# Cross and read products of a chunked recurrence: per head in two row tiles instead of block-diagonal over a pair of heads

## Chip, core and metric

One core of a Trainium2 chip runs the whole program. The metric is the device time in microseconds. The kernel before takes 1144.99 us, the median of three runs (1140.64 to 1148.37).

## What is computed

An attention recurrence over 768 tokens, for 4 batches x 8 heads of width 40, and then two gated feed-forward layers on the 3072 resulting rows of 320:

```
y[t]  = r[t] @ state
Sa    = state @ a[t]
state = state * w[t] - outer(Sa, b[t]) + outer(v[t], k[t])

x = y as (3072, 320)
x = ((x @ w1) * (x @ w2)) @ w3 @ w_out
x = relu(x @ w_in)**2 @ w_out2
```

## The kernel before

The recurrence is cut into windows of C = 64 tokens. There are WINDOWS = 24 of them: window n covers chunk n // 2 of one half of the batches, so that two windows in a row belong to different states. In a window X = 8 pairs of heads are worked on side by side. Head q = 0 of a pair lives in partitions 0 to 39, head q = 1 in 64 to 103 (`half_rows(q, D)`, with D = 40; `kept(q)` gives 0 to 63 and 64 to 103; E = 104).

A window goes through these steps on TensorE, each a group of small fp32 matmuls:

- `turn_w`, `turn_ar`, `turn_bk` (lines 602, 613, 622) transpose the loaded w, a with r, and b with k, so that the width lies along the partitions. VectorE makes the running product `decay` (L1121) and its reciprocal `undecay` (L1128), scales a into `azk` (`scale_a`, L1139) and b, k into `bkT` (`scale_bk`, L1146). ScalarE copies r into `rbd` (`copy_r`, L928).
- `cross` (L628) multiplies `bkT` of a pair (104 rows, 128 columns, the stationary side) with `azk` of the pair (104 rows, 2 x 64 columns, moving). It gives the scores of b and k against a, for both heads in one matmul. That is only right because `azk` is block-diagonal: head 0's rows are zero in head 1's columns and the other way round.
- `copy_blocks` on ScalarE (L935, L939) and `mask_ak` on VectorE (L1154, L1158) take the diagonal 32 x 32 blocks into `diag`, the off-diagonal one into `n10`, and the masked scores against k back into `azk`, into the very places that were zero. `fill_lanes` (L1167) turns `diag` into `blk`, and GpSimd (`invert`, L574 to L584) solves the unit triangular blocks, 62 dependent steps for a window.
- `turn_rows` (L637), `make_z` (L655, which uses both parts of `azk`), `make_u0`, `make_x1`, `make_u1` (L663, L683) solve for u.
- `turn_uv` (L699) transposes u and v into `uvT`, `add_state` (L707) makes the new state, `make_read` (L716) multiplies `uvT` of a pair (104 rows, 128 columns, stationary) with the block-diagonal `rbd` (104 rows, 2 x 64 columns, moving), `mask_read` (L1199) masks it into `ruv`, and `make_y` (L727, L731) sums the two parts of y. `turn_state` (L740) transposes the state.

All of these write one PSUM tensor `both` of two banks, `first` (columns 0 to 511) and `second` (512 to 1023). For cross and read, pair x has columns 128 x to 128 x + 127, head 0 in the first 64 of them: `by_pair` is this view, and both heads of four pairs share a bank.

The places of `azk` that `mask_ak` overwrote have to be zero again before `scale_a` and `cross` use the buffer two windows later. GpSimd does this in `clear(n)` (L565, L567), after `make_z` of window n (semaphore `z_made`) and after its own solution of window n; `azk_cleared` tells `scale_a` and the next `invert`. At the start GpSimd also clears the buffers in the list `clears` (L304, L558).

Between the groups TensorE takes pieces of the feed-forward layers. Every engine has a generator (`beside`, advanced by `next(beside)`, line 867 on TensorE) that is called at the same places of the window, 15 times in a window. The first 63 pieces turn w3 and multiply it with w_out (L777, L788), the later ones are `into_hidden` (L754, 512 moving columns), `fold` (L803) and `project` (L818, 320 moving columns). The order is written out by hand; nothing is scheduled by a planner.

Of the kernel before, what the change touches and what calls it, by code (L numbers as in the profile page):

```python
# [12 lines left out]
class Inputs:  # L13


    def __init__(self, nc, ctx, r, k, v, w, a, b):
        B, H, S, D = r.shape
        self.C, self.PAIRS, DP = 64, B // 2 * H // 2, 64

        def sb(name, shape):  # L20
            return ctx.enter_context(nc.sbuf_tensor(name, shape, F32))

        def sem(name):
            return ctx.enter_context(nc.semaphore(name))

        P, X, C = 128, self.PAIRS, self.C
        self.w_raw = sb("w_raw", [P, X, 2, DP])
        self.ar_raw = sb("ar_raw", [P, X, 2, DP])
        self.bk_raw = sb("bk_raw", [P, X, 2, DP])
        self.uv = [sb(f"uv{h}", [P, X, 2, DP]) for h in range(2)]  # L30
        self.zv = [sb(f"zv{h}", [P, X, 2, D]) for h in range(2)]
        self.azk = [sb(f"azk{h}", [P, X, 2, C]) for h in range(2)]
        self.rbd = [sb(f"rbd{h}", [P, X, 2, C]) for h in range(2)]
        self.sT = [sb(f"sT{h}", [P, X, D]) for h in range(2)]
        self.st = [sb(f"st{h}", [P, X, D]) for h in range(2)]
        self.zeros = sb("zeros", [P, C])
# [42 lines left out]
def attention_with_experts(nc, xT_dram, inputs, w1, w2, w3, w_out, w_in, w_out2, out):  # L79
# [4 lines left out]
    E = DP + D  # L84
# [30 lines left out]
    with ExitStack() as ctx:  # L115
# [7 lines left out]
        azk, rbd, sT, st, zeros = inputs.azk, inputs.rbd, inputs.sT, inputs.st, inputs.zeros  # L123
# [14 lines left out]
        invT = sb("invT", [P, X, BLK])  # L138
        x_row = sb("x_row", [P, X, D])
        uvT = sb("uvT", [P, X, 2 * C])  # L140
        ruv = sb("ruv", [P, X, 2, C])
        state_tmp = sb("state_tmp", [P, X, D])
        y_out = [sb(f"y_out{h}", [P, X, C]) for h in range(2)]
        ident = sb("ident", [P, P])
# [38 lines left out]
        solve, azk_cleared = sem("solve"), sem("azk_cleared")  # L183
        y_stored = [sem(f"y_stored{h}") for h in range(2)]

        filled = [sem(f"moe_filled{x}") for x in range(6)]
# [21 lines left out]

        def by_pair(rows=slice(0, P)):
            return both[rows].rearrange("s (x q t) -> s x q t", x=X, q=2)  # L210

        def by_head(bank, rows, cols=D):
            return bank[rows, 0:X * cols].rearrange("t (x d) -> t x d", x=X)
# [87 lines left out]
                eng.wait_ge(fold_stored[x], 64 * len(range(x, FT, RING)))  # L301


        clears = [azk[0], rbd[0], azk[1], rbd[1], *zv, *sT, *st]  # L304

        def split_w(at):

# [237 lines left out]
        def _(pool):  # L545
# [13 lines left out]
            pool.wait_ge(unit_turned, 1)  # L559
            STEPS = 2 * (BLK - 1)  # L560

            def clear(n):
                pool.wait_ge(z_made, n + 1)
                pool.wait_ge(solve, (STEPS + 1) * (n + 1))
                nc.gpsimd.memset(azk[n % 2][DP:P, :, 0, :], 0.0).then_inc(azk_cleared, 1)  # L565
                pool.wait_ge(azk_cleared, 2 * n + 1)
                nc.gpsimd.memset(azk[n % 2][0:DP, :, 1, :], 0.0).then_inc(azk_cleared, 1)  # L567

            def invert(n):
                at = (STEPS + 1) * n  # L570
                x, mine = blk[n % 2], inv[n % 2]
                wait(pool, inverse_turned, n - 1)
                wait(pool, azk_cleared, 2 * n)
                nc.gpsimd.tensor_copy(mine[:], inv_unit[:]).then_inc(solve, 1)  # L574
                pool.wait_ge(lanes_filled, n + 1)
                for j in range(BLK - 1, 0, -1):
                    lo = j // 4
                    tmp = inv_tmp[:, 0:j, lo:X]
                    pool.wait_ge(solve, at + 1)
                    nc.gpsimd.tensor_tensor(tmp, x[:, j, 0:j].unsqueeze(2).broadcast_to([P, j, X - lo]),  # L580
                                            mine[:, j:j + 1, lo:X].broadcast_to([P, j, X - lo]),
                                            ALU.mult).then_inc(solve, 1)
                    pool.wait_ge(solve, at + 2)
                    nc.gpsimd.tensor_tensor(mine[:, 0:j, lo:X], mine[:, 0:j, lo:X], tmp, ALU.add).then_inc(solve, 1)  # L584
                    at += 2

            invert(0)
            for n in range(WINDOWS):
                clear(n)
                if n + 1 < WINDOWS:  # L590
                    invert(n + 1)

        @block.tensor
        def _(pe):
# [30 lines left out]
            def cross(n):  # L625
                pe.wait_ge(scaled_bk, n + 1)
                for x in range(X):
                    last = nc.tensor.matmul(both[:, x * P:(x + 1) * P], bkT[0:E, x].rearrange("e z s -> e (z s)"),  # L628
                                            azk[n % 2][0:E, x].rearrange("e q t -> e (q t)"), start=True, stop=True)
                last.then_inc(crossed, 1)  # L630

            def turn_rows(n):
# [78 lines left out]
            def make_read(n):  # L711
                pe.wait_ge(uvT_copied, n + 1)
                if n + 2 < WINDOWS:
                    pe.wait_ge(state_summed, n + 1)
                for x in range(X):
                    last = nc.tensor.matmul(both[:, x * P:(x + 1) * P], uvT[0:E, x, :],  # L716
                                            rbd[n % 2][0:E, x].rearrange("e q t -> e (q t)"), start=True, stop=True)
                last.then_inc(read_made, 1)

            def make_y(n):  # L720
                half = n % 2
                pe.wait_ge(masked_ruv, n + 1)
                wait(pe, st_copied, n - 1)
                for x in range(X):
                    for q in range(2):
                        rows = half_rows(q, D)
                        nc.tensor.matmul(first[rows, x * C:(x + 1) * C], st[half][rows, x, :], rbd[half][rows, x, q, :],  # L727
                                         start=x == 0, stop=False, skip_group_check=True)
                for x in range(X):
                    for q in range(2):  # L730
                        last = nc.tensor.matmul(first[half_rows(q, D), x * C:(x + 1) * C], bk_row[half][:, x, q, :],  # L731
                                                ruv[:, x, q, :], start=False, stop=True, skip_group_check=True)
                last.then_inc(y_made, 1)

            def turn_state(n):
# [184 lines left out]
        def _(act):  # L920
            def copy_r(n):
                act.wait_ge(turned_ar, n + 1)
                if n < 2:
                    act.wait_ge(cleared, 2 * n + 2)
                wait(act, y_made, n - 1)
                for step, q in enumerate((1, 0)):
                    wait(act, scaled_a, (2 * n + 1) * step)
                    nc.scalar.copy(rbd[n % 2][kept(q), :, q, :], by_pair(kept(q))[:, :, 1, :]).then_inc(r_apart, 1)  # L928

            def copy_blocks(n):  # L930
                act.wait_ge(crossed, n + 1)
                wait(act, lanes_filled, n)
                for at in range(2):
                    rows = slice(BLK * at, BLK * (at + 1))
                    nc.scalar.copy(diag[rows], by_pair(rows)[:, :, 0, BLK * at:BLK * (at + 1)])  # L935
                for q in range(2):
                    lo = DP * q
                    wait(act, masked_ak, (2 * n + 1) * q)
                    nc.scalar.copy(n10[n % 2][lo:lo + BLK], by_pair(slice(lo, lo + BLK))[:, :, q, BLK:C]).then_inc(  # L939
                        blocks_copied, 1)  # L940

            def copy_rows(n):
# [174 lines left out]
        def _(dve):  # L1117
# [12 lines left out]
            def scale_a(n):  # L1130
                dve.wait_ge(turned_ar, n + 1)
                dve.wait_ge(decayed, n + 1)
                if n < 2:
                    dve.wait_ge(cleared, 2 * n + 1)
                wait(dve, azk_cleared, 2 * (n - 1))
                for q in range(2):
                    rows = kept(q)
                    wait(dve, r_apart, (2 * n + 1) * q)
# [11 lines left out]
            def mask_ak(n):  # L1150
                dve.wait_ge(crossed, n + 1)
                for at in range(2):
                    rows = slice(DP + BLK * at, DP + BLK * (at + 1))
                    nc.vector.tensor_copy(diag[rows], by_pair(rows)[:, :, 1, BLK * at:BLK * (at + 1)])  # L1154
                for q in range(2):
                    rows = half_rows(1 - q)
                    wait(dve, blocks_copied, (2 * n + 1) * q)
                    nc.vector.tensor_tensor(azk[n % 2][rows, :, q, :], by_pair(rows)[:, :, q, :],  # L1158
                                            above[rows].unsqueeze(1).broadcast_to([C, X, C]),
                                            ALU.mult).then_inc(masked_ak, 1)  # L1160

# [34 lines left out]

            def mask_read(n):
                dve.wait_ge(read_made, n + 1)
                nc.vector.tensor_tensor(ruv[:].rearrange("s x q t -> s (x q) t"),  # L1199
                                        both[:].rearrange("s (y t) -> s y t", t=C),  # L1200
                                        above[:].unsqueeze(1).broadcast_to([P, 2 * X, C]),
                                        ALU.mult).then_inc(masked_ruv, 1)
# [193 lines left out]
```

## Time and profile before

| | |
|---|---|
| median of three runs | 1144.99 us |
| profiled execution | 1147.82 us |
| its span, first to last instruction | 1145.3 us |
| PE busy (matmuls) | 1066.2 us, 93%, 11056 instructions |
| PE weight loads busy | 904.7 us, 79% |
| DVE busy | 634.8 us, 55% |
| POOL busy | 553.3 us, 48% |
| ACT busy | 410.3 us, 36% |
| mean granted TensorE clock | 0.972 |

Busy time on PE is the time in which at least one matmul is under way; their durations overlap, since the next one starts before the last has left the array. What a matmul costs in a dense stretch is therefore read from the distance of the starts: the length of a group in the timeline, less the duration of its last matmul, over the number of matmuls less one. PEld is the weight load that stands before every matmul, which overlaps with the matmuls. An fp32 matmul of the program is two instructions of each kind in the trace. A line like `104*128 104x128 f32` names rows and columns of the array in use, and then the operand: 104 partitions of 128 elements.

### The profile page before, as it was taken

To read this page: it belongs to the slowest core of one execution; us is meant where nothing else is said; L and a number is where in the kernel's file an instruction comes from. 1 tells how busy PE (TensorE), PEld (TensorE's weight loads), DVE (VectorE), ACT (ScalarE), POOL (GpSimd) and SP (SyncE) were. 2 spreads that over 40 slices of the span, in tenths; PEclk is the share of its full clock that TensorE was granted. 3 is DMA by queue.
4 is the path that set the end of the run, shared out by engine and by line. 5 is a ranking of instruction groups with operands and counts; after the bars stand their busy time and mean duration, and the time that the engine had idled before them with its cause. 6 is when DMAs were issued, how large, how long until landed. Compare 5 with 4: busy or idle time off the path is not lost.

```text
span 1145.3 us, 27871 instructions
## 1 busy us (share of the span) xinstructions
PE 1066.2 (93%) x11056; PEld 904.7 (79%) x11056; DVE 634.8 (55%) x986; ACT 410.3 (36%) x763; POOL 553.3 (48%) x1579
## 2 busy tenths in 40 slices
PE   4688775899998999999999999999999999999998
PEld 4466655787787888888888889888888888887897
DVE  5344444566876755666655666555666556333343
ACT  2233322333543433444333433333444333333232
POOL 4746544726557436557535656634755653700000
PEclk9898986899999999999999999999999999999999
DMA  9342436574676864655755566565458554447552
GB/s 185 69 110 66 97 69 161 164 200 117 184 179 220 234 156 137 152 137 155 204 146 129 139 164 167 163 169 134 130 155 180 178 138 122 123 137 243 167 173 80
DMA packets 269120, 172.74 MB, mean 151 GB/s; under 512 B 201408, under 2 KB 231104, under 8 KB 268992
## 3 DMA queue, kind: packets, MB, share of 16 engines
q1 hardware_dynamic: 268992, 170.97, 57.1%
q8 instruction: 88, 1.44, 0.6%
q14 instruction: 40, 0.33, 0.1%
HBM read 144.18 MB, written 26.74 MB: 149 GB/s over the span
## 4 chain that ended last, share of the span: by engine, by line
PE 82%; DVE 6%; issue 4%; ACT 2%; DMA 2%; SPq 2%; POOL 2%; DVEq 0%; ACTq 0%
PE moe_bank L754 29%; PE moe_bank L818 13%; PE moe_bank L803 9%; PE both L716 4%; PE both L628 4%; PE moe_bank L788 3%; PE both L663 3%; PE both L655 2%; PE both L731 2%; PE both L727 2%; PE both L699 2%; PE both L637 2%; PE both L613 1%; PE both L707 1%; PE both L622 1%
## 5 line engine op out<-in xcount | busy, mean ns | idle before, releaser
L580 POOL TENSOR_TENSOR inv_tmp<-blk,inv 128x60 f32<-128x60 f32 (+24 forms) x744 | 242.5, 326 | 272.0 <-DVE blk L1167 215.5
L584 POOL TENSOR_TENSOR inv<-inv,inv_tmp 128x60 f32<-128x60 f32 (+24 forms) x744 | 265.0, 356 | 58.3
L818 PE MATMUL moe_bank<-v_ring,h_hi 128*128 128x320 f32 x768 | 178.1, 319 | 0.0
L754 PE MATMUL moe_bank<-xT_hi,w_ring 128*128 128x512 f32 x480 | 134.0, 409 | 10.4 <-DVE xT_lo L1250 10.4
L1245 DVE TENSOR_TENSOR hidden<-left 128x512 f32<-128x512 f32 x96 | 67.5, 703 | 128.9 <-ACT left L1011 128.9
L754 PE MATMUL moe_bank<-x2T_hi,w_ring 128*128 128x512 f32 x480 | 132.9, 406 | 0.0
L818 PEld LDWEIGHTS moe_bank<-v_ring,h_hi 128*128 128x128 f32 x768 | 127.4, 189 | 3.3
L1233 DVE TENSOR_TENSOR h_lo<-hidden,h_hi 128x512 fp32r<-128x512 f32 x144 | 99.2, 689 | 47.1 <-ACT h_hi L999 46.6
L818 PE MATMUL moe_bank<-v_ring,h_lo 128*128 128x320 f32 x384 | 119.3, 311 | 0.0
L1011 ACT ACTIVATE left<-moe_bank 128x512 f32<-128x512 f32 x96 | 57.3, 597 | 172.0 <-PE moe_bank L754 100.4
L999 ACT CAST h_hi<-hidden 128x512 fp32r<-128x512 f32 x144 | 89.4, 621 | 77.2 <-DVE hidden L1241 38.2
L754 PEld LDWEIGHTS moe_bank<-xT_hi,w_ring 128*128 128x128 f32 x480 | 85.2, 190 | 27.0 <-issue 8.8
L754 PEld LDWEIGHTS moe_bank<-x2T_hi,w_ring 128*128 128x128 f32 x480 | 84.1, 188 | 15.0 <-ACT x2T_hi L1044 0.2
L803 PE MATMUL moe_bank<-h_hi,v_ring 128*128 128x512 f32 x288 | 93.4, 405 | 0.0
L1128 DVE RECIPROCAL undecay<-decay 104x256 f32<-104x256 f32 x48 | 83.5, 1743 | 0.2
L754 PE MATMUL moe_bank<-xT_lo,w_ring 128*128 128x512 f32 x288 | 81.9, 393 | 0.0
L754 PE MATMUL moe_bank<-x2T_lo,w_ring 128*128 128x512 f32 x288 | 81.2, 390 | 0.0
L1241 DVE TENSOR_TENSOR hidden<-left,moe_bank 128x512 f32<-128x512 f32 x48 | 32.8, 683 | 77.0 <-PE moe_bank L754 77.0
L818 PEld LDWEIGHTS moe_bank<-v_ring,h_lo 128*128 128x128 f32 x384 | 72.7, 189 | 0.0
L954 ACT COPY uv<-both 32x320 f32<-32x320 f32 x96 | 40.0, 417 | 85.1 <-PE both L663 83.8
L565 POOL MEMSET azk<- 64x512 f32 x24 | 12.5, 522 | 111.2 <-PE both L655 111.0
L754 PEld LDWEIGHTS moe_bank<-xT_lo,w_ring 128*128 128x128 f32 x288 | 54.5, 189 | 12.2
(98 smaller groups left out, 1658.0 us busy)
## 6 DMA issues: line engine op xcount, KB each, us to landing
w_ring<-gate_rows SPq DMA_DIRECT2D x40, 640.0 KB, 4.5
w_ring<-win_rows SPq DMA_DIRECT2D x40, 640.0 KB, 4.0
v_ring<-wout_rows SPq DMA_DIRECT2D x80, 320.0 KB, 2.9
v_ring<-fold_rows SPq DMA_DIRECT2D x48, 384.0 KB, 4.3
gate_rows<-w_ring SPq DMA_DIRECT2D x8, 640.0 KB, 3.4
win_rows<-w_ring SPq DMA_DIRECT2D x8, 640.0 KB, 4.1
wout_rows<-v_ring SPq DMA_DIRECT2D x16, 320.0 KB, 2.9
stage<-in_moe_w SPq DMA_DIRECT2D x8, 512.0 KB, 5.3
```

Of the source, the lines that this page charges most:

```text
L580: nc.gpsimd.tensor_tensor(tmp, x[:, j, 0:j].unsqueeze(2).broadcast_to([P, j, X - lo]), mine[:, j:j + 1, lo:X].broadcast_to([P, j, X - lo]) ...
L584: nc.gpsimd.tensor_tensor(mine[:, 0:j, lo:X], mine[:, 0:j, lo:X], tmp, ALU.add).then_inc(solve, 1)
L628: last = nc.tensor.matmul(both[:, x * P:(x + 1) * P], bkT[0:E, x].rearrange("e z s -> e (z s)"), azk[n % 2][0:E, x].rearrange("e q t -> e ...
L716: last = nc.tensor.matmul(both[:, x * P:(x + 1) * P], uvT[0:E, x, :], rbd[n % 2][0:E, x].rearrange("e q t -> e (q t)"), start=True, stop=True)
L754: last = nc.tensor.matmul(bank(use)[:], w, x, start=n == 0, stop=n == len(terms) - 1)
L803: last = nc.tensor.matmul(bank(f"x{m}")[:], weights[:, lo:lo + P], h[at % RING][:], start=f == 0 and n == 0, stop=f == FT - 1 and n == 2)
L818: last = nc.tensor.matmul(bank(f"o{s}")[:, 0:M], h[at % RING][:, s * P:(s + 1) * P], weights[:, rest * M:(rest + 1) * M], start=f == 0 and ...
L999: nc.scalar.copy(h_hi[at % RING][:], hidden[x % 2][:]).then_inc(hi_made, 1)
L1011: drain(nc.scalar.activation(left[x % 2][:], bank(use)[:], ACT.Relu), use)
L1128: nc.vector.reciprocal(undecay[0:E, xs], decay[n % 3][0:E, xs, 1:C + 1]).then_inc(undecayed, 1)
L1233: nc.vector.tensor_tensor(h_lo[at % RING][:], hidden[x % 2][:], h_hi[at % RING][:].bitcast(F32), ALU.subtract).then_inc(lo_made, 1)
L1245: nc.vector.tensor_tensor(hidden[x % 2][:], left[x % 2][:], left[x % 2][:], ALU.mult).then_inc(squared, 1)
```

## The change

`cross` and `make_read` no longer take both heads in one matmul. Each head has its own: 40 rows (partitions 0 to 39 or 64 to 103, thus two row tiles), the same 128 stationary columns, 64 moving columns. Head 0 of all pairs writes the bank `first`, head 1 the bank `second` (`by_half(q)`). The moving operand no longer has to be block-diagonal, so `rbd` becomes `rT` of half the size, which `make_y` reads too, and `clear` with its two memsets a window and the semaphore `azk_cleared` are gone, with four of the clears at the start. `ruv` is laid out with the head outermost, as the banks are. `scale_a` waits for `z_made` of the window two before, and the second masking of `mask_ak` no longer waits for `blocks_copied`, since ScalarE reads the other bank there.

```diff
@@ buffers @@
-        self.rbd = [sb(f"rbd{h}", [P, X, 2, C]) for h in range(2)]
+        self.rT = [sb(f"rT{h}", [P, X, C]) for h in range(2)]
...
-        ruv = sb("ruv", [P, X, 2, C])
+        ruv = sb("ruv", [P, 2, X, C])
...
+        def by_half(q, rows=slice(0, P)):
+            return (first, second)[q][rows].rearrange("s (x t) -> s x t", x=X)
...
-        clears = [azk[0], rbd[0], azk[1], rbd[1], *zv, *sT, *st]
+        clears = [*zv, *sT, *st]
@@ gpsimd @@
-            def clear(n):
-                pool.wait_ge(z_made, n + 1)
-                pool.wait_ge(solve, (STEPS + 1) * (n + 1))
-                nc.gpsimd.memset(azk[n % 2][DP:P, :, 0, :], 0.0).then_inc(azk_cleared, 1)
-                pool.wait_ge(azk_cleared, 2 * n + 1)
-                nc.gpsimd.memset(azk[n % 2][0:DP, :, 1, :], 0.0).then_inc(azk_cleared, 1)
...
-                wait(pool, azk_cleared, 2 * n)
...
-            for n in range(WINDOWS):
-                clear(n)
-                if n + 1 < WINDOWS:
-                    invert(n + 1)
+            for n in range(1, WINDOWS):
+                invert(n)
@@ tensor @@
                 for x in range(X):
-                    last = nc.tensor.matmul(both[:, x * P:(x + 1) * P], bkT[0:E, x].rearrange("e z s -> e (z s)"),
-                                            azk[n % 2][0:E, x].rearrange("e q t -> e (q t)"), start=True, stop=True)
+                    for q in range(2):
+                        rows = half_rows(q, D)
+                        last = nc.tensor.matmul(by_half(q)[:, x, :], bkT[rows, x].rearrange("e z s -> e (z s)"),
+                                                azk[n % 2][rows, x, q, :], start=True, stop=True)
...
                 for x in range(X):
-                    last = nc.tensor.matmul(both[:, x * P:(x + 1) * P], uvT[0:E, x, :],
-                                            rbd[n % 2][0:E, x].rearrange("e q t -> e (q t)"), start=True, stop=True)
+                    for q in range(2):
+                        rows = half_rows(q, D)
+                        last = nc.tensor.matmul(by_half(q)[:, x, :], uvT[rows, x, :], rT[n % 2][rows, x, :],
+                                                start=True, stop=True)
@@ scalar @@
-                if n < 2:
-                    act.wait_ge(cleared, 2 * n + 2)
...
-                    nc.scalar.copy(rbd[n % 2][kept(q), :, q, :], by_pair(kept(q))[:, :, 1, :]).then_inc(r_apart, 1)
+                    nc.scalar.copy(rT[n % 2][kept(q)], by_pair(kept(q))[:, :, 1, :]).then_inc(r_apart, 1)
@@ vector @@
-                wait(dve, azk_cleared, 2 * (n - 1))
+                wait(dve, z_made, n - 1)
...
-                    wait(dve, blocks_copied, (2 * n + 1) * q)
-                    nc.vector.tensor_tensor(azk[n % 2][rows, :, q, :], by_pair(rows)[:, :, q, :],
+                    nc.vector.tensor_tensor(azk[n % 2][rows, :, q, :], by_half(q, rows),
```

The instructions of TensorE around the read of a later window, in program order. Names are output<-inputs, the numbers are columns of the stationary and of the moving side, and a program's matmul counts once here. Before:

```order
L707 MATMUL both<-uv,bk_row 40x40 x15
...
L803 MATMUL moe_bank<-h_lo,v_ring 128x512
L716 MATMUL both<-rbd,uvT 128x128 [waits state_summed,uvT_copied]
L716 MATMUL both<-rbd,uvT 128x128 x7
L754 MATMUL moe_bank<-xT_hi,w_ring 128x512 [waits moe_drained0,w_loaded3]
```

With the change, at the same place:

```order
L703 MATMUL both<-uv,bk_row 40x40 x15
...
L801 MATMUL moe_bank<-h_lo,v_ring 128x512
L714 MATMUL both<-rT,uvT 128x64 [waits state_summed,uvT_copied]
L714 MATMUL both<-rT,uvT 128x64 x15
L752 MATMUL moe_bank<-xT_hi,w_ring 128x512 [waits moe_drained0,w_loaded3]
```

Eight matmuls of 128x128 have become sixteen of 128x64; what stands around them and what they wait for is the same.

On GpSimd, between the solution of window 0 and that of window 1, before:

```order
L580 TENSOR_TENSOR inv_tmp<-blk,inv 128x8 [waits solve]
L584 TENSOR_TENSOR inv<-inv,inv_tmp 128x8 [waits solve]
L565 MEMSET azk 64x8x64 [waits solve,z_made]
L567 MEMSET azk 64x8x64 [waits azk_cleared]
L574 COPY inv<-inv_unit 128x256 [waits azk_cleared]
L580 TENSOR_TENSOR inv_tmp<-blk,inv 128x31 [waits solve,lanes_filled]
```

With the change:

```order
L576 TENSOR_TENSOR inv_tmp<-blk,inv 128x8 [waits solve]
L580 TENSOR_TENSOR inv<-inv,inv_tmp 128x8 [waits solve]
L570 COPY inv<-inv_unit 128x256
L576 TENSOR_TENSOR inv_tmp<-blk,inv 128x31 [waits solve,lanes_filled]
L580 TENSOR_TENSOR inv<-inv,inv_tmp 128x31 [waits solve]
```

The two memsets and the wait for z are gone, and the next solution follows on the last.

## Rows read from the trace of the kernel before

**Rows 1.** Table of windows: stretch, its length, busy us of each engine.

```profile
core 0: us, PE busy (x) PEld busy (x) DVE busy (x) ACT busy (x) POOL busy (x), PEclk, DMA share, GB/s
0.00:200.00 200.00, 140.39 (x1624) 115.16 (x1624) 95.65 (x159) 53.57 (x110) 106.97 (x349) 0.88 0.51 108
400.00:1000.00 600.00, 598.74 (x6546) 509.96 (x6541) 355.08 (x539) 225.23 (x419) 335.55 (x940) 1.00 0.59 151
```

**Rows 2.** The page's part 4: shares of the chain that ended last.

```profile
PE 82%; DVE 6%; issue 4%; ACT 2%; DMA 2%; SPq 2%; POOL 2%; DVEq 0%; ACTq 0%
PE moe_bank L754 29%; PE moe_bank L818 13%; PE moe_bank L803 9%; PE both L716 4%; PE both L628 4%; PE moe_bank L788 3%; PE both L663 3%; PE both L655 2%; PE both L731 2%; PE both L727 2%; PE both L699 2%; PE both L637 2%; PE both L613 1%; PE both L707 1%; PE both L622 1%
```

**Rows 3.** The chain in order of time, window 0: start, us, what.

```profile
21.29 1.94 DVE blk L1167
```

**Rows 4.** Groups by line and form: busy us, mean ns, idle before.

```profile
L628 PE MATMUL both<-azk,bkT 104*128 104x128 f32 x384 | 52.4, 294 | 6.6 <-DVE bkT L1146 6.3
L716 PE MATMUL both<-rbd,uvT 104*128 104x128 f32 x384 | 48.7, 282 | 1.7 <-DVE state_tmp L1188 1.7
```

**Rows 5.** Timeline of TensorE from 500 to 536 us: start us, us, what.

```profile
500.07 1.13 PE L655 MATMUL both<-zv,azk 128*64 128x40 f32 x32
501.13 0.56 PE L818 MATMUL moe_bank<-v_ring,h_hi 128*128 128x320 f32 x2
...
505.71 1.95 PE L628 MATMUL both<-azk,bkT 104*128 104x128 f32 x16
507.41 0.55 PE L818 MATMUL moe_bank<-v_ring,h_hi 128*128 128x320 f32 x2
507.94 0.46 PE L818 MATMUL moe_bank<-v_ring,h_hi 128*128 128x320 f32 x2
508.24 0.31 PE L818 MATMUL moe_bank<-v_ring,h_lo 128*128 128x320 f32 x1
...
518.82 0.31 PE L818 MATMUL moe_bank<-v_ring,h_lo 128*128 128x320 f32 x1
519.06 0.65 PE L602 MATMUL both<-ident,w_raw 64*104 64x64 f32 x8
...
531.34 1.09 PE L727 MATMUL both<-rbd,st 40*40 40x64 f32 x32
...
535.45 0.81 PE L740 MATMUL both<-ident,sT 40*40 40x40 f32 x32
```

**Rows 6.** Lines of TensorE, 400 to 960 us: duration ns min/median/max, first and last start.

```profile
L628 PEld LDWEIGHTS both<-azk,bkT x208: 186/192/192, 421.6 to 923.1; 104*128 104x128 f32 x104
L628 PE MATMUL both<-azk,bkT x208: 272/275/377, 421.8 to 923.2; 104*128 104x128 f32 x104
...
L655 PEld LDWEIGHTS both<-zv,azk x448: 132/138/138, 415.9 to 959.6; 128*64 128x64 f32 x75, 104*64 104x64 f32 x75
L655 PE MATMUL both<-zv,azk x448: 222/229/251, 415.9 to 959.6; 128*64 128x40 f32 x75, 104*64 104x40 f32 x75
...
L727 PE MATMUL both<-rbd,st x448: 216/216/247, 406.0 to 949.2; 40*40 40x64 f32 x150
...
L740 PE MATMUL both<-ident,sT x448: 203/203/227, 410.1 to 953.2; 40*40 40x40 f32 x150
...
L637 PEld LDWEIGHTS both<-ident,bkT x104: 137/140/143, 430.0 to 930.5; 104*128 104x128 f32 x104
...
L602 PE MATMUL both<-ident,w_raw x104: 216/216/263, 435.6 to 935.8; 64*104 64x64 f32 x104
```

**Rows 7.** Groups by line on POOL, whole span.

```profile
L580 POOL TENSOR_TENSOR inv_tmp<-blk,inv 128x60 f32<-128x60 f32 (+24 forms) x744 | 242.5, 326 | 272.0 <-DVE blk L1167 215.5
L565 POOL MEMSET azk<- 64x512 f32 x24 | 12.5, 522 | 111.2 <-PE both L655 111.0
L558 POOL MEMSET azk<- 128x1024 f32 x2 | 1.9, 951 | 0.1
```

**Rows 8.** Timeline of VectorE in window 0.

```profile
19.96 1.41 DVE L1158 TENSOR_TENSOR azk<-both,above 64x512 f32<-64x512 f32 x2
```

More of the change, by code:

```diff
@@ L122, in attention_with_experts @@
         w_raw, ar_raw, bk_raw, uv, zv = inputs.w_raw, inputs.ar_raw, inputs.bk_raw, inputs.uv, inputs.zv
-        azk, rbd, sT, st, zeros = inputs.azk, inputs.rbd, inputs.sT, inputs.st, inputs.zeros
+        azk, rT, sT, st, zeros = inputs.azk, inputs.rT, inputs.sT, inputs.st, inputs.zeros
         loaded_w, loaded_ar, loaded_bk = inputs.loaded_w, inputs.loaded_ar, inputs.loaded_bk
@@ L182, in attention_with_experts @@
             sem("u1_copied"), sem("uvT_copied"), sem("state_placed"), sem("st_copied"))
-        solve, azk_cleared = sem("solve"), sem("azk_cleared")
+        solve = sem("solve")
         y_stored = [sem(f"y_stored{h}") for h in range(2)]
@@ L726, in make_y @@
                         rows = half_rows(q, D)
-                        nc.tensor.matmul(first[rows, x * C:(x + 1) * C], st[half][rows, x, :], rbd[half][rows, x, q, :],
+                        nc.tensor.matmul(first[rows, x * C:(x + 1) * C], st[half][rows, x, :], rT[half][rows, x, :],
                                          start=x == 0, stop=False, skip_group_check=True)
@@ L731, in make_y @@
                         last = nc.tensor.matmul(first[half_rows(q, D), x * C:(x + 1) * C], bk_row[half][:, x, q, :],
-                                                ruv[:, x, q, :], start=False, stop=True, skip_group_check=True)
+                                                ruv[:, q, x, :], start=False, stop=True, skip_group_check=True)
                 last.then_inc(y_made, 1)
@@ L934, in copy_blocks @@
                     rows = slice(BLK * at, BLK * (at + 1))
-                    nc.scalar.copy(diag[rows], by_pair(rows)[:, :, 0, BLK * at:BLK * (at + 1)])
+                    nc.scalar.copy(diag[rows], by_half(0, rows)[:, :, BLK * at:BLK * (at + 1)])
                 for q in range(2):
@@ L938, in copy_blocks @@
                     wait(act, masked_ak, (2 * n + 1) * q)
-                    nc.scalar.copy(n10[n % 2][lo:lo + BLK], by_pair(slice(lo, lo + BLK))[:, :, q, BLK:C]).then_inc(
+                    nc.scalar.copy(n10[n % 2][lo:lo + BLK], by_half(q, slice(lo, lo + BLK))[:, :, BLK:C]).then_inc(
                         blocks_copied, 1)
@@ L1153, in mask_ak @@
                     rows = slice(DP + BLK * at, DP + BLK * (at + 1))
-                    nc.vector.tensor_copy(diag[rows], by_pair(rows)[:, :, 1, BLK * at:BLK * (at + 1)])
+                    nc.vector.tensor_copy(diag[rows], by_half(1, rows)[:, :, BLK * at:BLK * (at + 1)])
                 for q in range(2):
                     rows = half_rows(1 - q)
-                    wait(dve, blocks_copied, (2 * n + 1) * q)
-                    nc.vector.tensor_tensor(azk[n % 2][rows, :, q, :], by_pair(rows)[:, :, q, :],
+                    nc.vector.tensor_tensor(azk[n % 2][rows, :, q, :], by_half(q, rows),
                                             above[rows].unsqueeze(1).broadcast_to([C, X, C]),
@@ L1198, in mask_read @@
                 dve.wait_ge(read_made, n + 1)
-                nc.vector.tensor_tensor(ruv[:].rearrange("s x q t -> s (x q) t"),
+                nc.vector.tensor_tensor(ruv[:].rearrange("s q x t -> s (q x) t"),
                                         both[:].rearrange("s (y t) -> s y t", t=C),
```

2 lines of the change are left out of this document (removed).

## The prediction

> **What bounds the kernel now.** Start with the table of windows [rows 1]. From 400 to 1000 us TensorE's matmuls are busy 598.74 us of 600, at granted clock 1.00; before 200 us it is 140.39 of 200. The chain of waits [rows 2] says the same: 82% of the span is PE. So from there on, and at the latest from 400 us, the time is the length of TensorE's own program, and whatever a product gets longer or shorter is paid or gained in full. In the first 200 us TensorE has holes, but the windows' work is one long dependence, in which the maskings and copies behind the cross product (L628) and the read (L716) wait for its last matmul; both lines are on the chain with 4% of the span each [rows 2]. All 24 cross and 24 read products count, 48 in all.
>
> Next, what one product costs. The groups by line [rows 4] show 384 matmuls for L628: 24 windows x 8 pairs x 2, since an fp32 matmul of the program is two instructions with a weight load each. L716 is the same. In the timeline [rows 5] the cross is 16 instructions in 1.95 us, the last of which takes 0.275 us [rows 6]: (1.95 - 0.275) / 15 = 0.112 us from start to start, 16 x 0.112 = 1.79 us a product.
>
> **The change on TensorE.** Sixteen matmuls of the program replace eight, so 32 instructions of 40 rows x 128 weight columns with 64 moving columns replace 16 of 104 rows x 128 with 128. The two heads use rows 0 to 39 and 64 to 103. Two terms decide: the time from pair to pair (one instruction for each head), and the price of going into the tiled form and out of it.
>
> The pair first. No row of before has two row tiles with all 128 columns; neighbours bound it. The y product L727 has 40 rows, 40 weight columns and 64 moving ones: (1.09 - 0.216) / 31 = 28 ns a start, 56 ns a pair [rows 5, 6]. This is the low end: 16 x 0.056 = 0.90 us a product. It has the new moving size, but 40 weight columns, not 128. The weight loads say more [rows 6]: medians of 138 ns for 64 columns and 192 for 128, so (192 - 138) / 64 = 0.84 ns for each further column. Where the moving side is small this shows in the spacing. With 40 moving columns each, L740 with 40 weight columns makes a pair in 2 x (0.81 - 0.203) / 31 = 39 ns, L655 with 64 in 2 x (1.13 - 0.229) / 31 = 58 ns: 0.8 ns for each further weight column. So the weight load sets the pair of L655. From there, 58 + 64 x 0.84 = 112 ns for 128 columns, which is what the untiled cross has per instruction. I take 112 ns a pair: the change halves the moving side and leaves the 128 weight columns, and each row tile still loads 16 times one after the other. Sixteen pairs are 1.79 us, as before: no gain. The high end is two tiles whose loads don't overlap: 224 ns, 3.58 us a product. Against it: one after the other, two loads of 40 columns would need 2 x 40 x 0.84 = 67 ns a pair in L740 (which has the heads in rows 0 to 39 and 64 to 103, as here), and it takes 39; two of 64 columns would need 107 in L655, and it takes 58. But those tiles differ in their columns; the new ones fill the same 128 columns from other rows, and that no row shows.
>
> The page "TensorEngine Tiling (Array Packing)" of the Trainium skill, section "Theoretical Speedup", promises up to twice the speed for a contraction of 64 or less; that would halve the product, and it is the first rival below. Its page "TensorE: Matmul & The Clock Gate", section "LDWEIGHTS", says that the load's time follows the number of columns and not of rows. In the trace the load grows with the columns (138 to 192 ns, rows 6); whether rows matter no pair of rows tells alone. By that rule nothing is gained.
>
> Now the price of the tiled form [rows 5]. Going in: after L818's last matmul at 518.82 the tiled L602 starts 0.24 us later, where L818's own step is 0.15 (507.94 to 508.24 for two): +0.09. Note that L602, with 64 rows, is already a row tile. Coming out: L655 starts at 500.07, the next L818 at 501.13, 1.06 us, of which 31 starts x 0.029 = 0.90 are its own: 0.16 left. The cross: 505.71 to 507.41, 1.70 less 15 x 0.112 = 1.68: 0.02 left. +0.14.  The first pair of a tiled group is somewhat longer than the others; I put 0.03 to 0.05 for it. Sum: 0.09 + 0.14 + 0.04 = 0.27 us a product. Bounds: nothing (if the entries vanish in other waits), and 0.35 with both ends read one step of rounding worse.
>
> Sum: 48 x (1.79 + 0.27 - 1.79) = +13.0 us. Cross and read of the slow-clock stretches (granted clock 0.88 over the first 200 us, rows 1) pay up to double for it, about +1.
>
> **The other parts.** POOL loses 48 clearing memsets of azk, 0.52 us each, 25 us in all, and four of the start memsets at 0.95 [rows 7]. It waits 215.5 us for the lanes and 111 us for z [rows 7]: nobody waited for L565, and the removed work was hidden. Only window 0's inversion is on the chain, and there no memset stands right ahead of it: the start's clears are four memsets of 0.95 us [rows 7] and six smaller ones, under 8 us in all, while the lanes are filled by L1167 at 21.29 + 1.94 = 23.2 us [rows 3]. Worth 0; at most the 1.04 us once, if window 1's inversion were late. VectorE: the second masking no longer waits for ScalarE's blocks. In window 0 the two maskings take 1.41 us from 19.96 [rows 8], so 0.70 each, without a gap worth counting, so that wait was free. Copies and maskings read the same number of elements, only from contiguous rows of one bank: bound by 0 and by 0.1 us each, off TensorE's limit after 400 us. scale_a now waits for z two windows back, long done. No DMA moves. Worth 0 together, -1 us at best.
>
> The profiled execution took 1147.82 us with a span of 1145.3, 2.5 around it, and stands 2.8 over the median of 1144.99. The difference carries over: 1145 + 13 + 1 = 1159 us.
>
> **Rivals.**
> (a) The pair goes at the moving side's pace. For it: L727's 56 ns a pair with the same rows and moving columns, and L602, 64 rows x 104 weight columns, whose 8 matmuls take (0.65 - 0.216) / 7 = 62 ns each [rows 5, 6], so 104 columns can be loaded in that time. Against it: L602 is a transpose, whose loads are shorter in general (140 ns for 128 columns in L637 against 192, rows 6), and L740, in 40 rows, keeps to the slope. Time: 48 x (0.90 + 0.27 - 1.79) = -30 us, 1115 us.
> (b) The loads of the two row tiles go one after the other, since both fill the same columns: the pair is 224 ns, 48 x (3.58 + 0.27 - 1.79) = +99 us, 1244 us. This decides from the point where a second tile's load starts only when the first has ended. Against it, L740 and L655.
> (c) No change: the entries are partly hidden by waits for VectorE (L628 waited 6.3 us for bkT in all, rows 4) and the freed POOL and VectorE give the rest back: 1145 to 1150.
> The other side of my forecast is (a): one mechanism, in the weight load of a 64-row tile, at 16 pairs x 56 ns saved for 48 products, against 13 us of entries; it wins as soon as a pair takes less than 112 - 270 / 16 = 95 ns.
>
> **How the numbers follow.** Forecast 1159 us, own range 1151 to 1165: 0.68. Rival (a) 0.15, (b) 0.09, (c) 0.08. A difference of 1% (11.4 us) is about the least that a measurement of this kernel tells from none. The forecast's +14 is just over it: I split it 0.38 slower, 0.30 same. Slower 0.38 + 0.09 = 0.47; same 0.30 + 0.08 = 0.38; faster 0.15. The range has to take in (a) to leave out no more than 0.2: 1114 to 1170. The likeliest case's own range is 1151 to 1165.
>
> **What would show it.** In the timeline after, the cross is 32 instructions in some 2.0 us: pairs 112 ns apart, weight loads 192 ns long, then 0.16 to the next matmul. If the pair is 56 ns (1.1 us for the group), (a) holds; if the loads of the two heads stand a full load apart and the group takes 3.8 us, (b). In the groups by line, L628 and L716 stay near 52 and 49 us busy with 768 matmuls each. POOL loses L565 and L567 with their wait for z. The forecast is wrong if TensorE's busy time between 400 and 1000 us falls clearly under 598 us, or if the cross gets shorter than 1.95 us.

## The result, and the profile after

The changed kernel takes 1164.22 us, the median of four runs (1157.51 to 1166.51), against 1143.74 us before. The ratio is 1.0166 with a 95% interval of 1.0109 to 1.0223. Measured again beside the experiments it was 1160.39 us against 1145.03, ratio 1.0141 (1.0104 to 1.0179). So the change costs 15 to 20 us. The prediction was 1159 us, 14 us more than before.

The profiled execution took 1157.51 us, its span is 1155.0. The table of windows, as in [rows 1]:

```profile
core 0: us, PE busy (x) PEld busy (x) DVE busy (x) ACT busy (x) POOL busy (x), PEclk, DMA share, GB/s
0.00:200.00 200.00, 144.78 (x1784) 117.53 (x1784) 97.71 (x161) 55.28 (x111) 99.94 (x336) 0.89 0.52 112
400.00:1000.00 600.00, 598.92 (x6947) 502.70 (x6941) 351.56 (x533) 222.70 (x414) 312.96 (x892) 1.00 0.58 149
```

TensorE is still busy for the whole stretch from 400 to 1000 us (598.92 us of 600), so the kernel is longer because TensorE's program is longer. The granted clock is 1.00 there, as before.

The groups by line of the two products, which answer to [rows 4]:

```profile
L624 PE MATMUL both<-azk,bkT 40*128 40x64 f32 x768 | 53.1, 293 | 6.2 <-DVE bkT L1140 5.9
L714 PE MATMUL both<-rT,uvT 40*128 40x64 f32 x768 | 49.7, 281 | 1.7 <-DVE state_tmp L1181 1.7
```

Twice the instructions, and nearly the same busy time: 53.1 us against 52.4 for the cross, 49.7 against 48.7 for the read. Halving the moving side and laying the heads side by side has bought nothing. The 1.7 us more here are also not the whole loss, since busy time doesn't show the gaps on either side of a group. For those one has to read the timeline of TensorE (start us, us, what), as in [rows 5]; here are two cross products of the steady stretch with what follows each:

```profile
507.52 2.00 PE L624 MATMUL both<-azk,bkT 40*128 40x64 f32 x32
509.45 0.56 PE L816 MATMUL moe_bank<-v_ring,h_hi 128*128 128x320 f32 x2
...
548.65 0.31 PE L816 MATMUL moe_bank<-v_ring,h_lo 128*128 128x320 f32 x1
548.89 2.00 PE L624 MATMUL both<-azk,bkT 40*128 40x64 f32 x32
550.82 0.56 PE L816 MATMUL moe_bank<-v_ring,h_hi 128*128 128x320 f32 x2
551.37 0.45 PE L816 MATMUL moe_bank<-v_ring,h_hi 128*128 128x320 f32 x2
```

And the durations of the cross's weight loads and matmuls in ns (min/median/max), which answer to [rows 6]:

```profile
L624 PEld LDWEIGHTS both<-azk,bkT x416: 182/188/188, 422.5 to 931.4; 40*128 40x128 f32 x139
L624 PE MATMUL both<-azk,bkT x416: 272/272/320, 422.5 to 931.4; 40*128 40x64 f32 x139
```

A group's 32 matmuls take (2.00 - 0.272) / 31 = 56 ns from start to start on average, 112 ns from pair to pair, as forecast. Then step through the second example with the kernel before at hand [rows 5]:

- going in: 548.65 to 548.89 is 0.24 us from L816's last matmul, where a step of that line is 0.15: +0.09;
- the group, first start to last: 2.00 - 0.27 = 1.73 against 1.95 - 0.275 = 1.675: +0.055;
- coming out: 548.89 to 550.82 is 1.93, less 1.73: 0.20 left, where the untiled cross had 0.03: +0.17;
- the first three steps of L816: 550.82 to 551.37 is 0.55, before 507.41 to 507.94 was 0.53: +0.02.

The sum is +0.335 us a product, 48 x 0.335 = 16 us. Some products cost less. Where the cross waits for VectorE's bkT anyway, going in is hidden behind that wait. In both kernels one such wait, in the window near 465 us, looks like this on TensorE, first before and then after:

```profile
463.89 0.85 PE L754 MATMUL moe_bank<-x2T_lo,w_ring 128*128 128x512 f32 x3
464.81 2.05 PE L628 MATMUL both<-azk,bkT 104*128 104x128 f32 x16
```

```profile
465.14 0.84 PE L752 MATMUL moe_bank<-x2T_lo,w_ring 128*128 128x512 f32 x3
466.06 2.00 PE L624 MATMUL both<-azk,bkT 40*128 40x64 f32 x32
```

The first row of each holds three matmuls that start some 0.23 us apart, so the next group could begin 0.69 us after it; both crosses begin 0.92 us after it, with and without a tiled form to go into. The group itself gains too: behind the wait the untiled cross lasts 2.05 us, 0.10 more than at 505.71 [rows 5], and the tiled one 2.00 as elsewhere. So such a product costs 0.335 - 0.09 - 0.10 = 0.145 us more than before. The waits of TensorE say how often bkT held the cross up (us in total, times, longest), before and then after:

```profile
PE both L628 <- DVE bkT L1146: 6.3, 6, 1.7
PE both L624 <- DVE bkT L1140: 5.9, 5, 1.7
```

Five or six times, at 0.19 us each: about 1 us of the 16 is not paid and 15 us remain. The repeated measurement gives 1160.39 - 1145.03 = 15.4.

The same price can be read over a long stretch. From the first matmul of one cross to the last matmul of the cross twelve windows later, the view of the line has 422.5 to 931.4 us, and before 421.8 to 923.2 [rows 6]: 508.9 against 501.4, 7.5 us for 24 products and one group, 0.31 a product at a granted clock of 1.00 in both. Of the first 400 us the profiles don't show this. There the 20 products of the first ten windows would cost 20 x 0.335 = 6.7 us, but the changed kernel's cross begins only 0.7 us later (422.5 against 421.8), and in the profile of e6_after_again 3.7 us later (425.5). That part holds the waits and the stretches at the lower clock, which differ from one execution to the next, and of the kernel before one execution was profiled. So the price in full is shown for the products after 400 us; that those of the first 400 us pay it too is taken over from the sum of 48, which fits the measured 15.4.

GpSimd's groups, as in [rows 7]:

```profile
L576 POOL TENSOR_TENSOR inv_tmp<-blk,inv 128x60 f32<-128x60 f32 (+24 forms) x744 | 239.2, 322 | 427.5 <-DVE blk L1160 370.9
L580 POOL TENSOR_TENSOR inv<-inv,inv_tmp 128x60 f32<-128x60 f32 (+24 forms) x744 | 269.5, 362 | 58.3
```

The memsets are gone, and the wait for the lanes has grown from 215.5 to 370.9 us: GpSimd was given time that it only waits away.

### The profile page after: what moved, and what is told of

Read it like the earlier page. It is cut to its first block, busy times and chain, and to the rows that moved or that the text cites. A ratio compares the mean times of both kernels' runs of the same rounds, so it can differ in the third digit from the quotient of the medians.

```text
span 1155.0 us, 29307 instructions
## 1 busy us (share of the span) xinstructions
PE 1084.1 (94%) x11824; PEld 909.8 (79%) x11824; DVE 634.7 (55%) x986; ACT 410.4 (36%) x763; POOL 520.6 (45%) x1527
## 4 chain that ended last, share of the span: by engine, by line
PE 65%; DVE 2%; issue 1%; DMA 1%; SPq 1%; ACT 0%; DVEq 0%; ACTq 0%
PE moe_bank L752 25%; PE moe_bank L816 13%; PE moe_bank L801 8%; PE both L714 3%; PE both L624 3%; PE both L659 2%; PE both L651 2%; PE both L729 1%; PE both L725 1%; PE both L695 1%; PE both L607 1%; PE both L703 1%; PE both L679 1%; PE both L633 1%; PE both L738 1%
## 5 line engine op out<-in xcount | busy, mean ns | idle before, releaser
L576 POOL TENSOR_TENSOR inv_tmp<-blk,inv 128x60 f32<-128x60 f32 (+24 forms) x744 | 239.2, 322 | 427.5 <-DVE blk L1160 370.9
L580 POOL TENSOR_TENSOR inv<-inv,inv_tmp 128x60 f32<-128x60 f32 (+24 forms) x744 | 269.5, 362 | 58.3
L816 PE MATMUL moe_bank<-v_ring,h_hi 128*128 128x320 f32 x768 | 179.1, 320 | 0.0
L816 PEld LDWEIGHTS moe_bank<-v_ring,h_hi 128*128 128x128 f32 x768 | 127.8, 190 | 4.8
L816 PE MATMUL moe_bank<-v_ring,h_lo 128*128 128x320 f32 x384 | 119.8, 312 | 0.0
L816 PEld LDWEIGHTS moe_bank<-v_ring,h_lo 128*128 128x128 f32 x384 | 73.0, 190 | 0.0
L752 PEld LDWEIGHTS moe_bank<-x2T_lo,w_ring 128*128 128x128 f32 x288 | 54.1, 188 | 12.5 <-DVE x2T_lo L1267 0.2
```

The lines of the kernel that those rows point to most:

```text
L752: last = nc.tensor.matmul(bank(use)[:], w, x, start=n == 0, stop=n == len(terms) - 1)
L816: last = nc.tensor.matmul(bank(f"o{s}")[:, 0:M], h[at % RING][:, s * P:(s + 1) * P], weights[:, rest * M:(rest + 1) * M], start=f == 0 and ...
```

## Experiments

The forecast rested on one claim: the weight load of 128 columns sets the step (called L here). The 112 ns after the change don't prove it by themselves. Two row tiles whose moving sides of 56 ns took turns would look the same. The first two experiments part these readings.

### The same halves without row tiles (e1_untiled64)

```diff
                 for x in range(X):
-                    last = nc.tensor.matmul(both[:, x * P:(x + 1) * P], bkT[0:E, x].rearrange("e z s -> e (z s)"),
-                                            azk[n % 2][0:E, x].rearrange("e q t -> e (q t)"), start=True, stop=True)
+                    for q in range(2):
+                        last = nc.tensor.matmul(both[:, x * P + q * C:x * P + (q + 1) * C],
+                                                bkT[0:E, x].rearrange("e z s -> e (z s)"),
+                                                azk[n % 2][0:E, x, q, :], start=True, stop=True)
```

This is the kernel before; the read is cut in the same way.

> The kernel before, with each cross and read matmul cut in two along its moving side only: still 104 rows and the block-diagonal operand, 128 weight columns, 64 moving columns for each head, no row tiles. 32 instructions a product instead of 16. Theory L (the weight load of 128 columns sets the step of 112 ns, whatever the moving side): steps of 112 ns, 32 x 0.112 = 3.58 us a product, no price of going into and out of a tiled form (0.03 us to the next matmul as before), so 48 x 1.79 = +86 us over before, about 1230 us. Theory M (the moving side sets the step, 56 ns for 64 columns, and in the changed kernel the two row tiles only took turns): steps of 56 to 62 ns, 1.8 us a product, time as before within 10 us.

Measured: 1251.33 us (one run) against 1148.34, +103 us. The timeline of a cross and the durations on its line:

```profile
563.56 3.68 PE L629 MATMUL both<-azk,bkT 104*128 104x64 f32 x32
567.05 0.54 PE L821 MATMUL moe_bank<-v_ring,h_hi 128*128 128x320 f32 x2
```

```profile
L629 PEld LDWEIGHTS both<-azk,bkT x384: 186/192/193, 426.9 to 928.5; 104*128 104x128 f32 x192
L629 PE MATMUL both<-azk,bkT x384: 219/275/323, 427.1 to 928.6; 104*128 104x64 f32 x192
```

Steps of (3.68 - 0.275) / 31 = 110 ns with only 64 moving columns. Before, with 128 moving columns, they were 112. So halving the moving side alone changes nothing: the step belongs to the weight load, and reading M falls. It also says what the row tiles of the change do: they let two loads of 128 columns pass in the time of one. Without them, the per-head form costs 3.4 us a product instead of 1.73. The expected +86 us came out as +103. The mean granted clock of this execution is 0.955 against 0.972; (1 - clock) x span is 56 us lost here and 32 before, 24 more. 86 + 24 = 110 is more than the 103, so the clock is enough to make up the difference; that it is the reason is argued from this sum and not tried.

### Fewer weight columns, fewer moving columns (e2_sizes)

```diff
-                        last = nc.tensor.matmul(by_half(q)[:, x, :], bkT[rows, x].rearrange("e z s -> e (z s)"),
+                        w = P if n < 2 else 96
+                        last = nc.tensor.matmul(by_half(q, slice(0, w))[:, x, :],
+                                                bkT[rows, x].rearrange("e z s -> e (z s)")[:, 0:w],
...
-                        last = nc.tensor.matmul(by_half(q)[:, x, :], uvT[rows, x, :], rT[n % 2][rows, x, :],
+                        m = C if n < 2 else 32
+                        last = nc.tensor.matmul(by_half(q)[:, x, 0:m], uvT[rows, x, :], rT[n % 2][rows, x, 0:m],
```

> The changed kernel, with part of both products left out from window 2 on: the cross takes 96 of the 128 weight columns (token rows 96 to 127 of the scores are not made anew), the read takes 32 of 64 moving columns of each head. Both stay in two row tiles. Theory L: the cross's pairs go down to 85 ns (112 - 32 x 0.84), its group to 16 x 0.085 = 1.36 us plus the last matmul; the read's pairs stay at 112 ns; time below the changed kernel by 22 x 0.43 = 9 us. Theory M: the cross's pairs stay at 112 ns, the read's fall to 56 to 60 ns; time below the changed kernel by 22 x 0.9 = 20 us.

The run leaves out part of both products, so that what it computes is not the recurrence's result; it is there for the steps. Measured: 1150.51 us (one run), with a span of 1148.0, 7 us under the changed kernel's, where 9 were expected. The two groups in the timeline, the cross at 505.89 and the read at 527.77, and the durations on their lines:

```profile
505.89 1.58 PE L625 MATMUL both<-azk,bkT 40*96 40x64 f32 x32
507.39 0.56 PE L819 MATMUL moe_bank<-v_ring,h_hi 128*128 128x320 f32 x2
...
527.77 1.98 PE L717 MATMUL both<-rT,uvT 40*128 40x32 f32 x32
529.68 0.56 PE L819 MATMUL moe_bank<-v_ring,h_hi 128*128 128x320 f32 x2
```

```profile
L625 PEld LDWEIGHTS both<-azk,bkT x416: 156/162/163, 421.7 to 924.8; 40*96 40x96 f32 x139
L625 PE MATMUL both<-azk,bkT x416: 244/245/294, 421.7 to 924.9; 40*96 40x64 f32 x139
...
L717 PEld LDWEIGHTS both<-rT,uvT x448: 182/188/189, 401.9 to 947.9; 40*128 40x128 f32 x150
L717 PE MATMUL both<-rT,uvT x448: 272/273/294, 401.9 to 948.0; 40*128 40x32 f32 x150
```

The cross with 96 weight columns takes (1.58 - 0.245) / 31 = 43 ns a start, 86 ns a pair, and the load itself falls from 188 to 162 ns. The read with half the moving columns takes (1.98 - 0.273) / 31 = 55 ns, 110 a pair, where 64 columns had 112. L holds in its numbers (85 and 112 were expected), and M in neither. The way out follows the weight columns too: the cross leaves 507.39 - 505.89 - 1.33 = 0.17 us behind its last start, the read with 128 weight columns 0.20.

### GpSimd's clears and the waits put back (e3_clears_back, and again as e7_clears_again beside e6_after_again)

```diff
-        clears = [*zv, *sT, *st]
+        clears = [azk[0], rT[0], azk[1], rT[1], *zv, *sT, *st]
...
+            def clear(n):
+                pool.wait_ge(z_made, n + 1)
+                pool.wait_ge(solve, (STEPS + 1) * (n + 1))
+                nc.gpsimd.memset(azk[n % 2][DP:P, :, 0, :], 0.0).then_inc(azk_cleared, 1)
...
-                wait(dve, z_made, n - 1)
+                wait(dve, azk_cleared, 2 * (n - 1))
...
+                    wait(dve, blocks_copied, (2 * n + 1) * q)
```

> The changed kernel with everything of before put back but TensorE's products and their views: GpSimd's four clears at the start (two of them half as large), its two clears of azk in every window, and all the waits on them and on the copied blocks. If all of that was hidden (theory H): the same time as the changed kernel, 1163 us within 3, ratio to before 1.013 to 1.020. If the freed GpSimd or the dropped waits gave something back in the first 200 us (rival S): slower than the changed kernel, by 3 to 6 us, ratio 1.019 to 1.025, and TensorE's windows in the first 200 us later by as much.

Measured: 1162.9 us against 1148.34, ratio 1.013 (1.0106 to 1.0153). That leans to theory H, but the changed kernel was not in the same rounds, and its own first measurement was 1.0166. So both were run again together, five rounds each, the changed kernel unaltered:

> The changed kernel again, unchanged, on the same chip and in the same rounds as the kernel with the clears put back. From the steady stretch a product costs 0.333 us more than before (sum of the way in, the group, the way out and the longer next step), 48 x 0.333 = 16 us, ratio 1.014. Theory H (clears and waits were hidden): within 2 us of the kernel with the clears. Rival S (the freed GpSimd gives back 3 to 6 us early on): faster than it by that.

> The kernel with GpSimd's clears and all their waits put back, once more, beside the changed kernel. Theory H: ratio to before 1.014, within 2 us of the changed kernel. Rival S: 3 to 6 us slower than it, ratio 1.017 to 1.020.

Measured: 1160.39 us for the changed kernel (ratio 1.0141, 1.0104 to 1.0179) and 1161.59 for the one with the clears (1.0133, 1.0092 to 1.0173). The medians stand 1.2 us apart, and the runs of each kernel spread over 8 us, so the 6 us of rival S would have shown, but its 3 us might not. GpSimd's groups in e3_clears_back show why:

```profile
L584 POOL TENSOR_TENSOR inv_tmp<-blk,inv 128x60 f32<-128x60 f32 (+24 forms) x744 | 237.6, 319 | 273.9 <-DVE blk L1175 217.3
L569 POOL MEMSET azk<- 64x512 f32 x24 | 12.5, 522 | 119.1 <-PE both L661 118.8
```

The clears wait 118.8 us for z, and the inversion behind them still waits 217.3 us for the lanes. Theory H holds as far as these runs can tell: the removal of 48 memsets, four start clears and the waits for the clears and for ScalarE's blocks is worth at most some 4 us, and the loss is there with and without it.

### Four tiles instead of two (e4_quad)

```diff
                     for q in range(2):
                         rows = half_rows(q, D)
-                        last = nc.tensor.matmul(by_half(q)[:, x, :], bkT[rows, x].rearrange("e z s -> e (z s)"),
-                                                azk[n % 2][rows, x, q, :], start=True, stop=True)
+                        for z in range(2):
+                            last = nc.tensor.matmul(by_half(q, half_rows(z))[:, x, :], bkT[rows, x, z, :],
+                                                    azk[n % 2][rows, x, q, :], start=True, stop=True)
```

This is the changed kernel, with the read cut in the same way. If the load of the weight columns is the limit, the columns have to be cut, not only the moving side.

> The changed kernel with each head's product cut once more, along the 128 weight columns: four tiles of 40 rows x 64 weight columns x 64 moving columns (head by head in the rows, the two halves of 64 in the columns), 64 instructions a product. Theory L: a step of four takes what L655's pair of 64 weight columns takes, 58 ns, so 16 x 0.058 = 0.93 us plus about 0.34 us for going in and out: 1.27 against 1.79 us of before and 2.1 of the changed kernel, 48 x (1.27 - 1.79) = -25 us against before, ratio 0.978. Rival F (a floor for the start of an instruction of some 18 ns, the smallest mean step seen in any group): 64 x 0.018 = 1.15 us plus 0.34, -14 us, ratio 0.988. Rival R (row tiles that fill the same columns take turns): a step of four takes 112 ns, as the changed kernel, ratio 1.016.

Measured: 1117.86 us (median of four) against 1148.34, ratio 0.9755 (0.9725 to 0.9785): 30 us faster than before, and faster than the changed kernel's 1160.39 by 43. The timeline of one cross, the durations on its line, and the steady stretch in the table of windows:

```profile
528.97 0.31 PE L819 MATMUL moe_bank<-v_ring,h_lo 128*128 128x320 f32 x1
529.21 1.16 PE L625 MATMUL both<-azk,bkT 40*64 40x64 f32 x64
530.30 0.56 PE L819 MATMUL moe_bank<-v_ring,h_hi 128*128 128x320 f32 x2
530.70 0.31 PE L819 MATMUL moe_bank<-v_ring,h_lo 128*128 128x320 f32 x1
```

```profile
L625 PEld LDWEIGHTS both<-azk,bkT x896: 128/135/136, 407.9 to 937.6; 40*64 40x64 f32 x180
L625 PE MATMUL both<-azk,bkT x896: 217/219/268, 407.9 to 937.7; 40*64 40x64 f32 x180
```

```profile
400.00:1000.00 600.00, 598.91 (x8080) 1.00 0.62 155
```

The 64 matmuls start every (1.16 - 0.219) / 63 = 15 ns on average, 60 ns for each four, beside 58 for L655's pair with the same weight columns [rows 5, 6]. Rival F's floor of 18 ns is not there, and rival R is out. The group lasts 0.94 us from first to last start; the next matmul comes 530.30 - 529.21 - 0.94 = 0.15 us later, a shorter way out than the 0.20 of the 128 columns. Against before that is 1.675 + 0.03 for the group and its way out, now 0.94 + 0.15, with 0.09 more on the way in and 0.02 after it: -0.5 us a product, 48 x 0.5 = 24 us. The ratio's interval leaves 25 to 32 us, so this sum lies just under it; what the rest is stays open. TensorE is as full as before, with 8080 matmuls in the stretch for 6546.

### The heads one after the other (e5_heads_in_turn)

```diff
-                for x in range(X):
-                    for q in range(2):
+                for q in range(2):
+                    for x in range(X):
                         rows = half_rows(q, D)
```

This is done in the changed kernel's cross alone.

> The changed kernel with the loops of the cross turned round: all eight products of head 0 first, then all eight of head 1, so that matmuls next to each other share a row tile. The read keeps the heads alternating. Theory L (the weight loads of one row tile go one after the other at 112 ns, those of two row tiles overlap only because the program alternates them): steps of about 110 ns throughout, the cross's group 3.5 us instead of 2.0, time 24 x 1.6 = +38 us over the changed kernel, about 1200 us. Rival Q (TensorE finds the other head's instructions in its queue by itself, order does not matter): pairs of 112 ns, group 2.0 us, time as the changed kernel.

Measured: 1219.73 us (one run) against 1145.03, and 59 us over the changed kernel, not 38. The timeline from a cross on:

```profile
535.47 3.39 PE L624 MATMUL both<-azk,bkT 40*128 40x64 f32 x32
538.79 0.56 PE L816 MATMUL moe_bank<-v_ring,h_hi 128*128 128x320 f32 x2
...
539.62 0.42 PE L816 MATMUL moe_bank<-v_ring,h_lo 128*128 128x320 f32 x1
539.84 0.73 PE L816 MATMUL moe_bank<-v_ring,h_hi 128*128 128x320 f32 x2
540.38 0.47 PE L816 MATMUL moe_bank<-v_ring,h_lo 128*128 128x320 f32 x1
540.64 0.73 PE L816 MATMUL moe_bank<-v_ring,h_hi 128*128 128x320 f32 x2
```

The group takes 3.39 - 0.27 = 3.12 us from first to last start, 1.39 more than with the heads alternating; 24 x 1.39 = 33 us. That is L's case and not Q's, if not in full (3.5 us was expected). In the trace the starts are 112 ns apart within each head, as theory L has it, and closer, most of them 54 to 58 ns, only for a few instructions at the seam between the heads, where the two row tiles overlap. The rest is a matter of the clock. The table of windows of TensorE, around an earlier cross at 445.92 and around this one:

```profile
core 0: us, PE busy (x), PEclk, DMA share, GB/s
446.00:449.50 3.50, 3.50 (x33) 1.00 1.20 212
449.50:453.00 3.50, 3.50 (x16) 1.00 0.15 55
...
535.50:539.00 3.50, 3.50 (x34) 1.00 0.94 168
539.00:542.50 3.50, 3.50 (x15) 0.60 0.31 126
542.50:546.00 3.50, 3.50 (x46) 0.92 0.36 94
546.00:550.00 4.00, 4.00 (x54) 1.00 0.29 82
```

At 535.5 the granted clock is 1.00 while the cross runs, 0.60 in the stretch behind it, 0.92 in the next and 1.00 again later. In the timeline L816's step is 0.26 us from 540.38 on where it is 0.15 elsewhere: TensorE at 1.2 GHz. What ran before the fall were 3.4 us of matmuls of 40 rows and 64 moving columns, but for the seam in one row tile at a time. Behind the cross at 445.92 the clock stays at 1.00; in the trace each of the 13 crosses after it has one such fall beside or behind it, while the changed kernel's profile has none after 400 us. The mean clock of the span is 0.950; (1 - clock) x span is 61 us lost against 29 in the changed kernel's profile, 32 more, and 33 + 32 = 65 beside the 63 by which its span (1218.0) is longer than 1155.0. So the order of the tiles costs twice: in the group, and by the clock behind it.

## Why the prediction was right

**What bounds it.** Right for the time after 400 us: TensorE's own program, in both traces full from 400 to 1000 us. That the products of the first 400 us, with their waits, count in full as well is the part of the sum that no profile shows.

**The pair.** Right, and now shown. 112 ns was read from weight loads and from L655's pairs, extrapolated from 64 to 128 columns. The changed kernel has 112, and e1_untiled64 and e2_sizes show that the columns of the weight load set it and the moving side doesn't. Rival (a) fell on exactly that. What spoke for (a), L602's 62 ns with 104 weight columns, can't be carried over from a transpose, as the prediction held against it; why a transpose's load is quicker was not tried. Rival (b), loads of two row tiles that take turns, is out: in the changed kernel they overlap, and e1_untiled64, 3.4 us a group, is what it would have looked like. This was the step that no row of before could show.

**The price of the tiled form.** Right in kind and too small in size: 0.27 forecast, 0.335 measured. Going in was right (0.09). The group was 0.055 longer where 0.04 was put for its first pair. The term that was mis-sized is coming out, +0.14 read from L655 with its 64 weight columns; with 128 it is +0.17, and 0.02 more in the steps behind. The runs show why: behind the last start there is 0.15 us with 64 weight columns (e4_quad), 0.17 with 96 (e2_sizes), 0.20 with 128. The upper bound of 0.35 held it.

**The slow clock.** The +1 us for products at the lower clock was not there in the pair of groups that can be compared. This is the cross of the sixth window, before and after, both at a granted clock of 0.50:

```profile
190.81 3.78 PE L628 MATMUL both<-azk,bkT 104*128 104x128 f32 x16 [1.32 <-DVE bkT L1146]
```

```profile
188.88 3.68 PE L624 MATMUL both<-azk,bkT 40*128 40x64 f32 x32 [1.32 <-DVE bkT L1140]
```

The group got shorter by 0.10 us. It stands behind a wait for bkT, like the one near 465 us, which got shorter by 0.05 (2.05 to 2.00), and the ways in and out of it lie in waits in both kernels. So the lower clock added nothing to the price of this product, and no run shows the +1 us.

**The other parts.** Right within what the runs can tell: e6_after_again and e7_clears_again differ by 1.2 us. Rival (c), that the freed engines give the price back, fell with it.

**The numbers.** 48 x 0.27 + 1 = 14 us was forecast; 48 x 0.335 less what the waits hide gives 15, and the two measurements 20 and 15. That the changed kernel was slower by just over 1%, and not the same within it, was the likelier side of a close call. The +14 also owes something to luck: the +1 for the slow clock, which no run shows, makes up for part of the 3 us by which 48 x 0.27 falls short. And the first measurement, 1164.22 us, stands only just under the upper end of the forecast's own range (1165). The runs of the same kernel spread by 9 us, and the clock goes with it: 1157.51 us at a mean clock of 0.975, 1166.51 us at 0.965.

## What to carry to other kernels

Before cutting small matmuls, ask which side of them sets the step: compare the distance of the starts with groups that have the same moving side and fewer weight columns. If it is the weight load, cut the weight columns (four tiles of 40 x 64: 1.675 us a product to 0.94); cutting the moving side or the rows alone leaves the step and adds some 0.3 us for each small tiled group between untiled ones. And alternate the tiles in the program's order: the same matmuls, head after head, took 3.1 us instead of 1.7.

## What the runs showed of the hardware that was not expected

- The way out of a tiled group grew with its weight columns: 0.15, 0.17 and 0.20 us to the next start with 64 (e4_quad), 96 and 128 of them (both e2_sizes).
- With a row tile of 40 rows the weight load of 128 columns took a median of 188 ns, with 104 rows 192 [rows 6]: the rows hardly mattered.
- In e5_heads_in_turn the granted clock was 0.60 in the stretch from 539.0 to 542.5 us, right behind a cross that had TensorE busy for 3.50 of 3.50 us by the profile's count, and it stayed at 1.00 behind an earlier one just as busy. So the clock fell here without a gap in TensorE's busy time. The crosses of e1_untiled64 are as long, with 104 rows, and behind none of them from 427 to 1062 us is there a fall in the trace. What about the cross brings it was not tried by itself.
- 64 small matmuls in four tiles started 15 ns apart on average (e4_quad), closer than L740 with 20 ns, the closest among the groups shown of the kernel before [rows 5, 6].
